# Turning q and k of attention by products with the identity, from runs of four tokens

### What does this kernel compute?

```python
scores = scale * np.matmul(q_c, k_c.transpose(0, 1, 2, 4, 3))   # q_c, k_c: (4, 8, 9, 64, 64)
scores = scores - np.max(scores, axis=-1, keepdims=True)
attn = np.exp(scores)
attn = attn / (np.sum(attn, axis=-1, keepdims=True) + 1e-09)
out = np.matmul(attn, v_c)
...
h = x @ w_in; g = h - np.tanh(h); x = g @ w_out                 # x: 2304 x 512, w_in: 512 x 2048
...
for e in range(8):
    out += P[:, e:e+1] * (np.maximum(x @ w1[e], 0.0) @ w2[e])   # w1[e]: 512 x 1024
```

### What does the change do?

q and k are each read by one transfer a step, in runs of four tokens (1 KB per partition and head), straight to where TensorE reads them; the copy on GpSimd, its semaphore and the buffers in `tmp` go. Each block of four of q or k was turned for both heads at once by a `transpose` of 128 columns; now each head's 64 columns are the weights of a product with the identity as moving operand, whose result goes to that head's half of the partitions, so 16 products a step stand where 8 transposes stood. k, now read in runs too, is written to PSUM with a stride of four elements, as q was.

```diff
+        q_in = [carve(FULL).rearrange("p (h r) -> p h r", h=2) for _ in range(3)]
+        k_in = [carve(FULL).rearrange("p (h r) -> p h r", h=2) for _ in range(3)]
...
+        def runs_of(src, j, b):
+            return src[b, 2 * j:2 * j + 2, 0:FULL, :].rearrange("h (p c) d -> p h (c d)", c=RUN)
...
             def load_q(i):
-                (j, b), par = STEP[i], i % 2
-                wait(sp, q_paired, i - 1)
-                for h in range(2):
-                    sp.dma_start(q_runs[par][:, h, :],
-                                 q[b, 2 * j + h, 0:FULL, :].rearrange("(p c) d -> p (c d)", c=RUN)
-                                 ).then_inc(q_loaded[par], 16)
+                j, b = STEP[i]
+                wait(sp, turned, i - 2)
+                sp.dma_start(q_in[i % 3], runs_of(q, j, b)).then_inc(q_loaded[i % 3], 16)
 
             def load_k(i):
                 j, b = STEP[i]
                 wait(sp, turned, i - 2)
-                for h in range(2):
-                    sp.dma_start(k_in[i % 3][:, :, h * HD:(h + 1) * HD],
-                                 k[b, 2 * j + h, 0:FULL, :].rearrange("(c p) d -> p c d", p=128)
-                                 ).then_inc(k_loaded[i % 3], 16)
+                sp.dma_start(k_in[i % 3], runs_of(k, j, b)).then_inc(k_loaded[i % 3], 16)
...
-            def pair_heads(i):
-                pool.wait_ge(q_loaded[i % 2], 32 * (i // 2 + 1))
-                wait(pool, turned, i - 2)
-                pool.tensor_copy(q_in[i % 3].rearrange("p c (h d) -> p h c d", h=2),
-                                 q_runs[i % 2].rearrange("p h (c d) -> p h c d", c=RUN)).then_inc(q_paired, 1)
...
-            pair_heads(0)
             for i in range(STEPS + 3):
...
-                if i + 1 < STEPS:
-                    pair_heads(i + 1)
...
-            for h in range(2):
-                act.dma_start(k_in[0][:, :, h * HD:(h + 1) * HD],
-                              k[0, h, 0:FULL, :].rearrange("(c p) d -> p c d", p=128)).then_inc(k_loaded[0], 16)
+            act.dma_start(k_in[0], runs_of(k, 0, 0)).then_inc(k_loaded[0], 16)
...
-                    for c in range(RUN):
-                        nc.tensor.transpose(T_ps[:, 0, :].rearrange("p (t c) -> p c t", c=RUN)[:, c, :],
-                                            q_in[s % 3][:, c, :], ident)
-                    for c in range(RUN):
-                        nc.tensor.transpose(T_ps[:, 1, c * 128:(c + 1) * 128], k_in[s % 3][:, c, :], ident)
+                    for x, src in enumerate((q_in[s % 3], k_in[s % 3])):
+                        for c in range(RUN):
+                            for h in range(2):
+                                dst = T_ps[h * HD:(h + 1) * HD, x, :].rearrange("p (t c) -> p c t", c=RUN)[:, c, :]
+                                nc.tensor.matmul(dst, src[:, h, c * HD:(c + 1) * HD], ident, start=True, stop=True)
```

More of the change, by code:

```diff
@@ L136, in carve @@
             return attn[:, taken[0] - n:taken[0]]
-        q_runs = [tmp[:, 512 * b:512 * (b + 1)].rearrange("p (h r) -> p h r", h=2) for b in range(2)]
-        q_in = [carve(FULL).rearrange("p (c h) -> p c h", h=128) for _ in range(3)]
-        k_in = [carve(FULL).rearrange("p (c h) -> p c h", h=128) for _ in range(3)]
+        q_in = [carve(FULL).rearrange("p (h r) -> p h r", h=2) for _ in range(3)]
+        k_in = [carve(FULL).rearrange("p (h r) -> p h r", h=2) for _ in range(3)]
         tail_in = [carve(B * 128).rearrange("p (b x) -> p b x", b=B) for _ in range(2)]
@@ L249, in build @@
         gate_loaded = sem("gate_loaded")
-        q_loaded = [sem("q_loaded0"), sem("q_loaded1")]
+        q_loaded = [sem(f"q_loaded{x}") for x in range(3)]
         k_loaded = [sem(f"k_loaded{x}") for x in range(3)]
         tail_loaded = [sem("tail_loaded0"), sem("tail_loaded1")]
-        q_paired = sem("q_paired")
         v_loaded = [sem(f"v_loaded{x}") for x in range(3)]
@@ L771, in tanh11 @@
             def tanh11(i, n):
-                if i == n == 0:
-                    act.wait_ge(q_paired, STEPS)
                 tanh_into_a(i, n, C11, kept11, c11_made)
@@ L1538, in turn @@
                 if s < STEPS:
-                    pe.wait_ge(q_paired, s + 1)
-                    pe.wait_ge(k_loaded[s % 3], 32 * (s // 3 + 1))
+                    pe.wait_ge(q_loaded[s % 3], 16 * (s // 3 + 1))
+                    pe.wait_ge(k_loaded[s % 3], 16 * (s // 3 + 1))
                     j, b = STEP[s]
                     pe.wait_ge(tail_loaded[j % 2], 64 * (j // 2 + 1))
-                    for c in range(RUN):
-                        nc.tensor.transpose(T_ps[:, 0, :].rearrange("p (t c) -> p c t", c=RUN)[:, c, :],
-                                            q_in[s % 3][:, c, :], ident)
-                    for c in range(RUN):
-                        nc.tensor.transpose(T_ps[:, 1, c * 128:(c + 1) * 128], k_in[s % 3][:, c, :], ident)
+                    for x, src in enumerate((q_in[s % 3], k_in[s % 3])):
[3 more added lines that the diff above has]
+                                nc.tensor.matmul(dst, src[:, h, c * HD:(c + 1) * HD], ident, start=True, stop=True)
                     last = nc.tensor.transpose(TAIL_ps[:, 0:128], tail_in[j % 2][:, b, :], ident)
```

### What did one profiled run look like?

How to read it: one execution, slowest core, us unless ns; L and a number is a source line. 1 busy time by engine, 2 the same in 40 slices (tenths; PEclk the granted TensorE clock), 3 DMA queues, 4 the chain that set the end, 5 groups by cost and what they waited for, 6 DMA issues and landing times.

```text
span 1986.5 us, 31780 instructions
## 1 busy us (share of the span) xinstructions
PE 1953.3 (98%) x11251; PEld 1797.4 (90%) x11251; DVE 1238.5 (62%) x1893; ACT 855.0 (43%) x1545; POOL 633.5 (32%) x829
## 2 busy tenths in 40 slices
PE   7899999999999999999999999999999999999999
PEld 6799999999889889998889988999888998899988
DVE  6887787888876456654455544665445655455553
ACT  5755555555444334443344433444334443344431
POOL 6611212122333333333333333333333333333330
PEclk9999999999999999999999999999999999999999
DMA  9622222233422112221522211222152221122211
GB/s 207 136 64 69 60 64 64 65 128 128 159 82 72 58 63 74 74 70 58 196 84 72 71 58 63 74 74 69 58 196 85 71 69 61 64 74 73 69 58 42
DMA packets 118204, 167.80 MB, mean 84 GB/s; under 512 B 33392, under 2 KB 66672, under 8 KB 118128
## 3 DMA queue, kind: packets, MB, share of 16 engines
q1 hardware_dynamic: 98288, 113.42, 19.2%
q0 software_dynamic: 18240, 52.97, 8.2%
q10 hardware_dynamic: 1600, 0.39, 0.1%
HBM read 151.01 MB, written 15.73 MB: 84 GB/s over the span
## 4 chain that ended last, share of the span: by engine, by line
PE 85%; DVE 6%; ACT 3%; issue 2%; POOL 2%; DMA 2%; SPq 1%; POOLq 0%; DVEq 0%; ACTq 0%
PE ps L1589 13%; PE ps L1591 13%; PE ps L1590 13%; PE ps L1717 13%; PE ps L1716 13%; PE ps L1715 13%; PE ps L1662 2%; PE ps L1663 2%; PE ps L1664 2%; DVE up_lo L1088 1%; DVE up_lo L1093 1%; DMA up_raw<-in_moe_w 1%; ACT up_hi L729 1%; POOL up_raw L613 1%; DMA up_raw<-in_moe_w_in 0%
## 5 line engine op out<-in xcount | busy, mean ns | idle before, releaser
L1589 PE MATMUL ps<-set_b,up_hi 128*128 128x384 f32 x1456 | 489.2, 336 | 5.6 <-DVE up_lo L1093 3.7
L1591 PE MATMUL ps<-set_b,up_lo 128*128 128x384 f32 x1456 | 487.0, 335 | 0.0
L1590 PE MATMUL ps<-set_b,up_hi 128*128 128x384 f32 x1456 | 486.9, 334 | 0.0
L588 POOL DMA_DIRECT2D up_raw<-in_moe_w x276 | 200.3, 730 | 451.0 <-DVE up_lo L1093 419.2
L1589 PEld LDWEIGHTS ps<-set_b,up_hi 128*128 128x128 f32 x1456 | 273.3, 188 | 11.1 <-DVE up_lo L1093 4.6
L1590 PEld LDWEIGHTS ps<-set_b,up_hi 128*128 128x128 f32 x1456 | 273.3, 188 | 2.9
L1591 PEld LDWEIGHTS ps<-set_b,up_lo 128*128 128x128 f32 x1456 | 273.3, 188 | 0.0
L1308 DVE SCALAR_TENSOR_TENSOR acc<-ps,P,acc 128x512 f32<-128x512 f32 x126 | 94.6, 751 | 283.5 <-PE ps L1717 283.5
L725 ACT ACTIVATE up_hi<-up_raw 128x768 fp32r<-128x768 f32 x120 | 101.2, 843 | 362.4 <-DMA up_raw<-in_moe_w 310.2
L607 POOL TENSOR_TENSOR up_raw<-up_raw 128x256 f32<-128x256 f32 x120 | 90.2, 752 | 425.2 <-DVE up_lo L1088 425.1
L1715 PE MATMUL ps<-dn,h 128*128 128x512 f32 x576 | 224.4, 390 | 1.3 <-DVE dn L1098 1.3
(11 more groups left out here) (134 smaller groups left out, 3413.8 us busy)
## 6 DMA issues: line engine op xcount, KB each, us to landing
dn_raw<-in_moe_w SPq DMA_DIRECT2D x192, 256.0 KB, 2.6
up_raw<-in_moe_w POOLq DMA_DIRECT2D x92, 256.0 KB, 3.1
up_raw<-in_moe_w POOLq DMA_DIRECT2D x184, 128.0 KB, 2.8
dn_raw<-in_moe_w_out SPq DMA_DIRECT2D x48, 256.0 KB, 2.7
xs<-ring SPq DMA_DIRECT2D x28, 384.0 KB, 2.9
set_b<-xs SPq DMA_DIRECT2D x12, 768.0 KB, 5.6
up_raw<-in_moe_w_in SPq DMA_DIRECT2D x24, 256.0 KB, 2.7
up_raw<-in_moe_w_in SPq DMA_DIRECT2D x48, 128.0 KB, 2.8
```

Of the source, the lines that this page charges most:

```text
L588: pool.dma_start(up_raw[:, at * 256:at * 256 + width].rearrange("p (k f) -> p k f", f=128), w1_v[ds(e, 1), :, kt, f * 128:(f + 1) * 128].r ...
L1589: nc.tensor.matmul(dst, ah, bh, start=first and kt == 0, stop=False, skip_group_check=True)
L1590: nc.tensor.matmul(dst, ah, bl, start=False, stop=False, skip_group_check=True)
L1591: last = nc.tensor.matmul(dst, al, bh, start=False, stop=kt == 1, skip_group_check=True)
```

### How fast was the old version?

| | before |
|---|---|
| time, median of 3 | 1991.02 us |
| the profiled execution, its time and its span | 1988.13 us, 1986.5 us |
| TensorE, matmul busy | 1953.3 us (98%) |
| VectorE, ScalarE, GpSimd busy | 1238.5, 855.0, 633.5 us |
| mean granted TensorE clock | 1.0 of full speed |
| DMA packets | 118204, 167.80 MB; under 512 B 33392 |
| DMA engines' busy share, first 1/40 of the span | 96% |
| 18 to 34 us: TensorE, VectorE, ScalarE, GpSimd busy | 13.93, 13.02, 11.64, 12.89 of 16 us |

### Faster or slower?

Run time stayed within half a per cent, up by 0.48%.

The kernel after takes 1999.85 us, the median of 7 runs (1996.99 to 2004.15); in the same comparison the kernel before takes 1990.99 us, the median of 7 (1989.37 to 1994.71). The ratio is 1.0048, with a 95% interval of 1.0038 to 1.0057: 8.9 us slower. The profiled execution of after took 1999.85 us, its span is 1998.2 us (before 1986.5 us).

A forecast was written before the change was run, and what follows sets the result against it. Attention was taken as bound by the cycle of TensorE's turn, ScalarE's PSUM copy and the next turn, with TensorE full. First turns +4, twelve steps +5, last +1, start under -1, tail about -1: +8 us, 1999 us (1991 to 2007).

The forecast's parts named there:

- The price of a product: In each step's turns of q and k: 53 to 58 ns an instruction, 32 in about 1.8 us, 0.9 us more.
- The other side: Turns bound by weight loads: 31 ns an instruction, 0.15 us more, kernel 1985 us; faster by over 0.2% had chance 0.13.
- The twelve steps from the fourth turn to the last: Attention, 18.22 to 68.14 us: 4.16 us a step against a new floor of 4.5; +4 us without stalls, +5 with.
- The first three turns: Attention's first three turns of q and k: the extra cost of the products about doubles there, adding 4 us.
- The start: Start of attention, where TensorE waits 6.6 us on k: gives back under 1 us.
- The last turn: Last turn of q and k in attention: adds 1 us.
- the tail of attention: End of attention, held by VectorE and ScalarE: absorbs about 1 us of the total.

### Why was the prediction right, and where it missed?

**The main cause.** The kernel is slower because TensorE, which sets the pace of attention together with the copies that wait for its turns, takes 1.89 us a step for the 16 products of 64 columns where eight full turns took 0.87 to 0.93 us. With the products put into the kernel before and everything else of the change left out it took 1998.51 us against 1989.98 us, a ratio of 1.0045 (1.0029 to 1.0062), as the whole change has 1.0048 (1.0038 to 1.0057). With the new transfers and full turns of the same size (each over two tokens of one head, so the same work but not the same scores) it took 1989.73 us, a ratio of 1.0001 (0.9991 to 1.0011). Cheaper reads and the copy saved on GpSimd bought nothing that can be measured.

The total came out as forecast, 8 us, but of the five terms of the sum only one had its size right; the errors of the other four cancel. That part of the hit is luck. The terms follow, read in the profiled executions of the kernels before and after.

**The price of a product: right.** The prediction took 53 to 58 ns an instruction, 1.8 us for 32, from the product with v, which has the same form with 64 moving columns; it called this an estimate and didn't show the step from 31 ns. It measured 59 ns and 1.89 us; a step without a stall grew from 3.62 to 4.54 us, by 0.92 us where 0.9 was said. The other side, in which weight loads set the price and an instruction stays at 31 ns, did not happen. The starts in the trace show what the mean is made of: two instructions, one on each half of the array's columns, start together, in most turns 6 or 7 ns apart, and a new pair starts every 109 ns. The Trainium skill, in "TensorE: Matmul & The Clock Gate", Part 3 on packing small matmuls, says that products placed on different columns of the array run at the same time; the trace agrees, with these pairs. That the alternation is worth something is shown by exchanging the loops: with head 0's four products and then head 1's a turn took 2.49 us, and the kernel 2006.05 us in its one run.

A full turn, 128 columns by 128, is one record, and the next starts 109 ns later. In its place stand two products of half the width with two records each: four records in two pairs, 218 ns, so twice the turn for each block of 128 tokens although the halves run side by side. The Trainium skill, in "TensorEngine Tiling (Array Packing)", Gotcha 2 on feature incompatibilities, says that tiling the columns excludes the transpose mode for f32 operands; no run here tries a turn of half the width in that mode.

**The twelve steps from the fourth turn to the last: right in kind, 2 us too low.** The prediction had them grow by about 5 us. They grew from 49.9 to 57.0 us, by 7.1 us: the products add 11 us to twelve steps, and the stalls fell from 6.5 to 2.5 us, where about 1 was counted. Two of the stalls left, 0.93 and 0.79 us, are gaps for which the profile names no releaser. The prediction credited the shrinking to the copy saved and to k's larger pieces. With the products alone the same twelve steps took 56.7 us, so the longer step alone does it.

**The first three turns: wrong.** "The first three turns add 4 us" rests on a doubled price for all three of them (three times 1.8 us would even be 5.4 us, and the step from there to 4 isn't given). From the first turn to the fourth it was 11.6 us before and 13.1 us after, 1.5 us more. Only the first turn cost double: its products took 3.62 us from their start to the block of tails, those of the second and third turn 1.90 us. TensorE reached its full rate earlier. The windows of the profile print a granted clock of 1.00 from the start of the span, but the clock records of the traces begin, at full speed, only at 18.5 us before and 19.5 us with the new transfers and full turns, and already at 11.2 us after, 10.2 us with the products alone and 10.5 us with the loops exchanged. Ahead of them the lengths of equal work have to tell the rate, and they agree: the first score products (x40) took 1.34 us at 10.0 us before and 0.81 us at 12.3 us after, and before still took 1.35 us for them at 16.9 us. With the products alone they took 0.81 us at 11.9 us; with the new transfers and full turns 1.35 us at 11.2 and at 18.1 us. So with the products TensorE comes to its full rate, 2.4 GHz, 7 to 9 us sooner; before that its work took nearly twice as long, as at 1.2 GHz. The Trainium skill, in "TensorE: Matmul & The Clock Gate", Part 4 on PE-mode transpose, says that turns in transpose mode don't count as busy for the clock as other products do; all five kernels agree with it. They don't prove it, as the products also kept TensorE at work for 3.6 us on end before the rise, and the full turns for 1.7 us at a time.

**The start: wrong in sign, small.** It was to give back under 1 us; the first turn began at 6.95 us instead of 6.59 us, and at 7.8 us with the new transfers and full turns. One transfer of 256 KB for the first k didn't land sooner than two of 128 KB.

**The last turn: right, and the tail of attention: 1 us too small.** The last turn was to add 1 us and the tail to absorb about 1. The last turn began 8.9 us late (77.08 against 68.14), the block of tails behind it 10.0 us late (79.04 against 69.07), so the turn added 1.0 us. The last product with v began 8.0 us late (96.60 against 88.63), so the tail absorbed 2.0 us. Most of that stands at one place: the kernel before had a gap of 1.64 us with no releaser there, at 71.6 us, and the kernel after had none. The prediction didn't reason about it.

**What the sum left out.** These terms give 0.4 + 1.5 + 7.1 + 1.0 - 2.0 = 8.0 us, where the prediction had -1 + 4 + 5 + 1 - 1 = 8. The profiled execution of after then lost more, in code that the change leaves alone. Windows of after (window, its length, busy us and instructions of PE, PEld, DVE, ACT, POOL, granted clock, DMA share, GB/s):

```profile
66.00:82.00 16.00, 15.06 (x382) 13.62 (x378) 13.13 (x26) 11.88 (x20) 9.34 (x10) 1.00 0.61 159
82.00:98.00 16.00, 12.61 (x213) 11.12 (x215) 15.18 (x23) 11.70 (x28) 9.14 (x11) 0.95 0.12 38
98.00:114.00 16.00, 15.95 (x99) 15.54 (x96) 12.43 (x23) 11.29 (x23) 2.01 (x2) 0.94 0.27 83
```

Around 98 us the granted clock was at its lower level for 3.4 us, and the delay against before grew from 8.0 us to 9.5 us across it. TensorE had been busy for 12.6 of 16 us around its start; but the kernel before, with 12.7 of 16 us at 74 to 90 us, and the kernel with the products alone, with 12.9 of 16 us at 82 to 98 us, stayed at 1.00 there, so why the clock fell in this execution is open.

A further 2.3 us came in the stretch that the kernel before does from 290 to 565 us, and stayed: with VectorE's instructions of the two traces matched in order, the delay is 9.4 us at its start and 11.7 us at its end. It is no chance of one execution: the kernel with the products alone went from 7.1 to 10.5 us late over the same work (1.7 us of that can be a dip of the clock at 515 us, 3.4 us at the lower level), the kernel with the loops exchanged from 15.1 to 17.9 us without any dip, and the one with the new transfers and full turns went from 1.4 to 1.2 us. A part of it is in TensorE's waits for the buffers `kept`, 4.4, 4.7 and 4.1 us from 106 to 700 us in the three kernels with products against 3.0 us before and 3.1 us with full turns on the new transfers. What links these to the products isn't shown. The two profiled executions differ by 11.7 us and the medians by 8.9 us, because the profiled execution of before (1988.13 us) lies 2.9 us under the median of its kernel and that of after lies at the median.

### What carries over to other kernels?

A layout that is cheaper to read can make TensorE's turns dearer: here it puts the same token of the two heads 256 elements apart, and the change turns each head by half-width f32 products, at twice the price of a full turn of both. Before splitting an f32 turn, price it from a product of the same form in the same trace (records per product, start to start), and look whether the stage has TensorE free; here a step without stalls had none. A stall that shrinks in the whole change need not shrink by the part meant for it: a longer step hides the same waits, which only a run of the longer step alone can tell. If products of half the width must stand, alternate the halves: 1.89 us against 2.49 us for the same instructions.

### What was not expected of the hardware?

- With products of f32 in place of the first full turns TensorE comes to its full rate sooner: its first clock record at full speed starts at 10.2 to 11.2 us in three kernels with products, and at 18.5 and 19.5 us in two with full turns.
- Products of the two halves overlap even when they aren't neighbours in the program: with four products of one half followed by four of the other, a turn took 2.49 us, where 3 to 3.4 us were expected if only neighbours could.
- With the transfers alone, waits on data that went came back as idle time with no releaser in the trace (5.1 us against 1.8 us in attention), also in the middle of equal products. Ten such gaps of over 0.2 us in four kernels all ended 1.3 to 1.7 us after a 16 KB packet of kind "instruction"; what makes one late is open.
- All three kernels with products lost another 2.3 to 3.4 us between 290 and 565 us, in code that is the same in all; neither kernel with full turns did.
